# Landing places for the first weights, the filling of the first x, and the order of VectorE's masked copies

**Profile.** One profiled execution on the slowest core, in us unless ns is written; L12 is line 12 of the kernel. 1 busy time (PEld: TensorE's weight loads), 2 busy tenths in 40 slices (PEclk: granted clock), 3 DMA queues, 4 the chain that ended last, 5 costly groups with the idle time before them and its releaser, 6 DMA issues.

```text
span 1031.5 us, 27033 instructions
## 1 busy us (share of the span) xinstructions
PE 953.8 (92%) x11872; PEld 922.7 (89%) x11872; DVE 548.6 (53%) x900; ACT 456.4 (44%) x859; POOL 54.0 (5%) x62
## 2 busy tenths in 40 slices
PE   3647999999989999999999999999999999999998
PEld 3537989888988889899888999999999999999998
DVE  7758558567477566585574443443343433443333
ACT  2343643644634635536445576333333333333332
POOL 2011000000000000000000164000000000000000
PEclk8567999999999999999999999999999999999999
DMA  6154121130130211211200651000000000000000
GB/s 167 43 142 116 25 54 48 25 87 15 31 95 7 68 51 25 54 48 24 58 22 2 216 176 44 1 24 1 23 0 24 0 23 0 23 0 24 1 24 24
DMA packets 15413, 47.29 MB, mean 46 GB/s; under 512 B 2864, under 2 KB 6832, under 8 KB 15312
## 3 DMA queue, kind: packets, MB, share of 16 engines
q1 hardware_dynamic: 12720, 38.21, 13.1%
q0 software_dynamic: 1952, 6.81, 2.1%
q10 hardware_dynamic: 640, 0.72, 0.3%
HBM read 35.71 MB, written 8.85 MB: 43 GB/s over the span
## 4 chain that ended last, share of the span: by engine, by line
PE 82%; DVE 9%; issue 4%; ACT 3%; DMA 1%; DVEq 0%; ACTq 0%
PE psum L1089 37%; PE psum L1102 34%; PE psum L941 4%; DVE blocks L667 2%; DVE arena L613 2%; PE psum L1043 1%; DVE arena L580 1%; ACT expo L411 1%; PE psum L1002 1%; PE psum L903 1%; ACT expo L409 1%; PE psum L950 1%; PE psum L1038 1%; DVE gate L713 1%; DVE x_lo L700 1%
## 5 line engine op out<-in xcount | busy, mean ns | idle before, releaser
L1089 PE MATMUL psum<-x_hi,w_split 128*128 128x384 f32 x1536 | 395.6, 338 | 1.0 <-issue 1.0
L1102 PE MATMUL psum<-g_hi,w_split 128*128 128x384 f32 x1536 | 393.2, 337 | 0.0
L1089 PE MATMUL psum<-x_lo,w_split 128*128 128x384 f32 x768 | 264.9, 345 | 21.2 <-DVE x_lo L700 19.3
L1089 PEld LDWEIGHTS psum<-x_hi,w_split 128*128 128x128 f32 x1536 | 281.9, 189 | 1.2 <-issue 1.1
L1102 PEld LDWEIGHTS psum<-g_hi,w_split 128*128 128x128 f32 x1536 | 278.5, 189 | 0.0
L1102 PE MATMUL psum<-g_lo,w_split 128*128 128x384 f32 x768 | 262.0, 341 | 0.0
L420 ACT ACTIVATE g_hi<-gate 128x384 fp32r<-128x384 f32 x256 | 134.5, 525 | 169.5 <-DVE gate L713 87.0
L718 DVE TENSOR_TENSOR g_lo<-gate,g_hi 128x384 fp32r<-128x384 f32 x256 | 142.8, 558 | 124.1 <-ACT g_hi L420 123.4
L1089 PEld LDWEIGHTS psum<-x_lo,w_split 128*128 128x128 f32 x768 | 144.9, 189 | 25.9 <-DVE x_lo L700 15.2
L711 DVE TENSOR_TENSOR gate<-expo,psum 128x384 f32<-128x384 f32 x128 | 70.9, 554 | 162.8 <-ACT expo L416 162.8
L713 DVE SCALAR_TENSOR_TENSOR gate<-expo,psum 128x384 f32<-128x384 f32 x128 | 70.9, 554 | 150.1 <-ACT expo L411 150.1
(11 more groups left out here) (64 smaller groups left out, 454.4 us busy)
## 6 DMA issues: line engine op xcount, KB each, us to landing
v_sb<-v_tokens_dram SPq DMA_DIRECT2D x8, 576.0 KB, 5.8
staging<-weights_dram POOLq DMA_DIRECT2D x11, 384.0 KB, 4.9
arena<-w_channels_dram SPq DMA_DIRECT2D x14, 288.0 KB, 4.9
arena<-k_channels_dram SPq DMA_DIRECT2D x14, 288.0 KB, 4.2
arena<-r_channels_dram SPq DMA_DIRECT2D x14, 288.0 KB, 4.7
x_scratch<-x_sb SPq DMA_DIRECT2D x7, 576.0 KB, 3.4
arena<-x_scratch SPq DMA_DIRECT2D x1, 4032.0 KB, 12.4
blocks<-weights_dram SPq DMA_DIRECT2D x9, 384.0 KB, 3.5
```

The source lines that it names most:

```text
L1089: mm = pe.matmul(hidden(f), w_tile(f, lo, m * P), xx, start=n == 0, stop=n == 3 * KT - 1)
L1102: mm = pe.matmul(acc(to, m), w_tile(f, lo, (KT + m) * P), gg, start=f == 0 and n == 0, stop=f == NF - 1 and n == 2)
```

**Timings so far.**

- time, median of 3 (lowest to highest): 1036.31 us (1035.52 to 1036.63)
- profiled execution: time, span: 1033.64 us, 1031.5 us
- TensorE busy, of the span: 953.8 us, 92%
- VectorE busy: 548.6 us, 53%
- ScalarE busy: 456.4 us, 44%
- chain that ended last, by engine: TensorE 82%, VectorE 9%, issue 4%, ScalarE 3%, DMA 1%

**Reference program.**

```python
# attention with a decayed state: B=4, H=8, S=768, D=48
for t in range(S):
    cur = np.einsum('bhd,bhe->bhde', u[None] * kt, vt)
    y[:, :, t] = np.einsum('bhd,bhde->bhe', rt, state + cur)
    state = wt[:, :, :, None] * state + np.einsum('bhd,bhe->bhde', kt, vt)
x = y.transpose(0, 2, 1, 3).reshape(B * S, H * D)          # 3072 x 384
h = x @ moe_w_in                                           # 384 x 2048
x = np.where(h > 0.0, h, np.exp(np.minimum(h, 0.0)) - 1.0) @ moe_w_out
h = x @ moe2_w_in
out = (h * (1.0 / (1.0 + np.exp(-1.702 * h)))) @ moe2_w_out
```

**Modification.**

- The weights of the first MLP land in five places instead of three; `expo` and `gate` are the two new ones, each used once. Units 5 and later use the old three in turn.
- The first x is split in three pieces of 384 columns with a semaphore each, and the first `up` waits piece by piece. Its gap rows are filled from three queues: two pieces each on SyncE's and ScalarE's, the third block on GpSimd's.
- In step 0 the banks of `kv` and `y` change places, and `keys_values(0)` and `near(1)` each lose one wait. The first copy of y stands before the tree of step 1.
- At the very start VectorE clears k's halves before w's, and clears two parts of PSUM in place of all of it; `first_level(5, 1)` moves ahead of `first_turn(0)`.
- In step 1 the attention begins one unit of the MLP later (`s=1`); weights 8 to 15 are lowered one at a time.
- In every step each masked copy moves up in VectorE's order, `pick_diag(i + 1, 1)` included, and the tree of the next step moves up in front of unit 13.

```diff
-        w1_raw = [staging[:, 0:WF], staging[:, WF:2 * WF], x2_flat[:, 0:WF]]
+        gate_flat, expo_flat = gate[:].rearrange("p f n -> p (f n)"), expo[:].rearrange("p f n -> p (f n)")
+        w1_raw = [staging[:, 0:WF], staging[:, WF:2 * WF], x2_flat[:, 0:WF], expo_flat, gate_flat]
...
         def kv_banks(i):
+            return (FIRST[0], FIRST[1], FIRST[2]) if is_first(i) else BANKS
+
+        def y_banks(i):
             return (FIRST[3], FIRST[4], FIRST[5]) if is_first(i) else BANKS
-
-        def y_banks(i):
-            return (FIRST[0], FIRST[1], FIRST[2]) if is_first(i) else BANKS
...
+        def w1_place(f):
+
+            return f if f < NW1 else (f - NW1) % 3
+
+        def w1_turn(f):
+
+            return 1 if f < NW1 else (f - NW1) // 3 + 2
+
...
+        def gaps_filled(engine, i):
+
+            if is_first(i):
+                engine.wait_ge(gap_first, 32)
+            engine.wait_ge(gap_low, i * 48 + 32)
+            engine.wait_ge(gap_high, i * 48 + 32)
 
...
-                    for m in range(KT):
+                    for m in range(2 if is_first(i) else KT):
                         sp.dma_start(x_raw[48:64, m, :], y3[16 * m:16 * m + 16, 0, :]).then_inc(gap_low, 16)
...
-                    pool.dma_start(w1_raw[f % NW1], weights1[f]).then_inc(w1_in[f % NW1], 16)
+                    pool.dma_start(w1_raw[w1_place(f)], weights1[f]).then_inc(w1_in[w1_place(f)], 16)
...
                     load(f)
-                for f in range(NW1, NF):
+                for f in range(NW1, 8):
                     pool.wait_ge(wlo_done, f - NW1 + 1)
+                    load(f)
+                pool.wait_ge(xc_done, N_XC)
+                pool.wait_ge(yc_done, N_YC)
+                pool.dma_start(x_raw[48:64, 2, :], y3[32:48, 0, :]).then_inc(gap_high, 16)
+                pool.dma_start(x_raw[112:128, 2, :], y3[96:112, 0, :]).then_inc(gap_high, 16)
+                for f in range(8, NF):
+                    pool.wait_ge(wlo_done, f - 3 + 1)
                     load(f)
                 with pool.Fori(1, STEPS) as i:
...
                     if z == 0 and (type(i) is not int or i > 0):
-                        act.wait_ge(xlo_done, i)
-                        act.wait_ge(gap_low, i * 48)
                         if type(i) is int and i == 1:
-                            act.wait_ge(gap_first, 48)
+                            act.wait_ge(xlo_first, KT)
                         else:
-                            act.wait_ge(gap_high, i * 48 - 48)
+                            act.wait_ge(xlo_done, i - 1)
+                        gaps_filled(act, i - 1)
                     act.activation(tokens(x_raw[:], z), of_heads(i, z, 0, KT), ACT.Copy).then_inc(xc_done, 1)
                     act.activation(tokens(y3[:], z), of_heads(i, z, KT, U), ACT.Copy).then_inc(xc_done, 1)
 
+                def first_split():
+
+                    gaps_filled(act, 0)
+                    for m in range(KT):
+                        act.activation(x_hi[0][:, m * T:(m + 1) * T], x_raw[:, m, :], ACT.Copy).then_inc(xhi_first, 1)
+
                 def split(g, q):
 
-                    act.wait_ge(gap_low, g * 48 + 48)
-                    if is_first(g):
-                        act.wait_ge(gap_first, 48)
-                    else:
-                        act.wait_ge(gap_high, g * 48)
+                    gaps_filled(act, g)
                     act.activation(x_hi[q][:, :], x_raw[:].rearrange("p m n -> p (m n)"), ACT.Copy).then_inc(xhi_done, 1)
 
                 def split2(g, q, last_two=False):
@@ -429,8 +453,8 @@
                     act.activation(x2_sb[:, 0, :], acc(0, 0), ACT.Copy).then_inc(acc_act, 1)
 
                 def w1_high(f):
-                    act.wait_ge(w1_in[f % NW1], 16 * (f // NW1 + 1))
-                    act.activation(w_split[:, 2 * f * WF:2 * f * WF + WF], w1_raw[f % NW1],
+                    act.wait_ge(w1_in[w1_place(f)], 16 * w1_turn(f))
+                    act.activation(w_split[:, 2 * f * WF:2 * f * WF + WF], w1_raw[w1_place(f)],
                                    ACT.Copy).then_inc(whi_done, 1)
 
                 def w2_high(f):
...
-                def step(i, g, q, more=True):
+                def step(i, g, q, more=True, s=0):
+
+                    def higher(f):
+
+                        after = {2: 9, 3: 10, 5: 11, 7: 12, 8: 13, 9: 14, 10: 15}
+                        if is_first(g) and f in after:
+                            w1_high(after[f])
 
                     if type(g) is not int or g > 0:
                         evacuate(g - 1)
-                    for f in range(2, 8):
+                    for f in range(2, 8 + s):
                         whole(g, f)
-                        if type(g) is int and g == 0 and f < 6:
-                            w1_high(2 * f + 5)
-                            if f < 5:
-                                w1_high(2 * f + 6)
-                    elu(g, 8)
+                        higher(f)
+                    elu(g, 8 + s)
                     off32(i, 0)
-                    gate_hi(g, 8)
+                    gate_hi(g, 8 + s)
                     off32(i, 1)
-                    whole(g, 9)
+                    higher(8 + s)
+                    whole(g, 9 + s)
+                    higher(9 + s)
                     for z in range(3):
                         kt_copy(i, z)
-                    whole(g, 10)
+                    whole(g, 10 + s)
                     assemble(i, 0)
                     assemble(i, 1)
-                    whole(g, 11)
+                    whole(g, 11 + s)
                     assemble(i, 2)
                     assemble(i, 3)
-                    whole(g, 12)
+                    whole(g, 12 + s)
                     if more:
                         for u in range(U):
                             bonus(i + 1, u)
-                    elu(g, 13)
+                    whole(g, 13 + s)
                     y_copy(i, 0)
-                    gate_hi(g, 13)
                     y_copy(i, 2)
-                    whole(g, 14)
+                    whole(g, 14 + s)
                     split(g + 1, 1 - q)
-                    whole(g, 15)
+                    for f in range(15 + s, NF):
+                        whole(g, f)
                     for f in range(2):
                         whole(g + 1, f)
...
-                for f in range(3):
+                for f in range(NW1):
                     w1_high(f)
+                for z in range(3):
+                    kt_copy(0, z)
                 act.wait_ge(cleared_b, 1)
                 off32(0, 0)
-                for z in range(3):
-                    kt_copy(0, z)
                 off32(0, 1)
                 for j in range(4):
                     assemble(0, j)
+                for f in range(NW1, 7):
+                    w1_high(f)
                 y_copy(0, 0)
                 y_copy(0, 2)
                 act.wait_ge(xc_done, N_XC)
                 act.wait_ge(yc_done, N_YC)
-                for m in range(KT):
+                for m in range(2):
                     act.dma_start(x_raw[112:128, m, :], y3[64 + 16 * m:80 + 16 * m, 0, :]).then_inc(gap_first, 16)
-                for f in range(3, 6):
-                    w1_high(f)
-                split(0, 0)
+                w1_high(7)
+                first_split()
                 for u in range(U):
                     bonus(1, u)
-                for f in range(6, 7):
-                    w1_high(f)
+                act.wait_ge(wlo_done, NW1)
                 for f in range(2):
                     whole(0, f)
-                for f in range(7, 9):
-                    w1_high(f)
-                step(1, 0, 0)
+                w1_high(8)
+                step(1, 0, 0, s=1)
                 with act.Fori(1, B - 1) as b:
                     step(b * 2, b * 2 - 1, 1)
                     step(b * 2 + 1, b * 2, 0)
...
+                        gaps_filled(dve, i - 1)
                     dve.tensor_copy(tokens(x_raw[:], 1), of_heads(i, 1, 0, KT)).then_inc(yc_done, 1)
                     dve.tensor_copy(tokens(y3[:], 1), of_heads(i, 1, KT, U)).then_inc(yc_done, 1)
 
+                def first_split():
+                    for m in range(KT):
+                        dve.wait_ge(xhi_first, m + 1)
+                        dve.tensor_tensor(x_lo[0][:, m * T:(m + 1) * T], x_raw[:, m, :],
+                                          x_hi[0][:, m * T:(m + 1) * T].bitcast(F32), ALU.subtract).then_inc(xlo_first, 1)
+
                 def split(g, q):
-                    dve.wait_ge(xhi_done, g + 1)
+                    dve.wait_ge(xhi_done, g)
                     dve.tensor_tensor(x_lo[q][:, :], x_raw[:].rearrange("p m n -> p (m n)"),
                                       x_hi[q][:, :].bitcast(F32), ALU.subtract).then_inc(xlo_done, 1)
...
-                    dve.tensor_tensor(w_split[:, at + WF:at + 2 * WF], w1_raw[f % NW1],
+                    dve.tensor_tensor(w_split[:, at + WF:at + 2 * WF], w1_raw[w1_place(f)],
```

(227 more changed lines are left out.)

**Outcome.** Faster: a run takes 2.8% less time than it did.

The changed kernel takes 1005.64 us (median of 4 runs, 1003.23 to 1009.95) against 1035.99 us for the kernel before: ratio 0.9716, 95% interval 0.9698 to 0.9735. That is 30.4 us faster, where 21 us were forecast. The profiled execution took 1003.23 us, its span 1001.2 us; that of the kernel before took 1033.64 us, its span 1031.5 us.

A forecast was written before the change was run, and what follows sets the result against it. The prediction took TensorE, busy for 92% of the span, to bound the kernel, so removing its idle time is the gain. Terms of 6 + 4 + 11 = 21 us gave 1015 us, range 1006 to 1025 us.

The forecast's parts named there:

- the 10 us forecast for it: At the start: 6 us for an earlier first layer-one product and 4 us for TensorE's idle time behind it.
- The term for the later steps: Steps mixing attention with the first MLP: removing TensorE's waits for x's low part and masked copies, 11 of 14.8 us.
- The list of waits: Later steps: TensorE waits 6.6 us for the low part of x, 4.7 and 3.5 us for masked copies, together 14.8 us.
- the allowance for growth and gap transfers: Later steps: growth and gap transfers still stand before the same products, so only 11 of 14.8 us was taken.
- That each of the masked copies could move without a new wait: Later steps: growth in front already awaits the levels each masked copy needs, so the new order adds no wait.
- The first product of the first MLP at 56 us instead of 62: Start: five places, x in three, gaps from three queues and x's copy ahead of the tree bring it forward 6 us.
- 4 us for one weight per unit and one unit of the MLP ahead of the first level: Behind the first product: these two moves take back 4 us of TensorE's 7.7 us idle in two 10 us stretches.
- The feared way to a slower kernel: Masked copies delay gates every step, gap transfers land later at the start: about 1040 us; slower by over 0.2%, chance 0.03.

**Why the forecast had the right sign and was a third too small.**

The kernel gained 30.4 us where 21 us were forecast; 1005.64 us lies just under the low end of the stated range, 1006 us. The main cause of the measured gain is the order of VectorE's work beside TensorE, and most of it lies in the six later intervals between steps, not at the start. With the masked copies and the tree put back in the later steps, the gain over the kernel before shrinks from 30.4 to 9.7 us; with that new order alone in the kernel before, 19.0 of the 30.4 us are already there (1015.38 us). What is left for the start, 11.4 us, is near the 10 us forecast for it.

- **The term for the later steps** was forecast at 11 us, out of 14.8 us of waits, and the new order alone measured 19.0 us. This is the step that failed, in two ways. The list of waits was too short: it was read from 180 us on, which leaves out most of one of the six intervals that the order acts on (another 2.2 us of the same waits, between 123.7 and 180 us), and it left out 1.3 us in which the transposition of k waits for masked copies. With these there were 18.3 us of waits to remove. The order alone brings 3.7 us from step 1 to step 2 and 14.1 us in the five steps after. And the allowance for growth and gap transfers that would still stand before the same products was not needed: of the waits for masked copies nothing is left, and of 6.6 us of waits for the low part of x 1.2 us. Beyond the waits, the same matmuls took 2.1 us less busy time over the five steps (335.8 us before, 333.6 us after, 336.0 us with the order put back); why was not tested. That each of the masked copies could move without a new wait, since the growth in front of it already awaits the same level, was right: put back alone they cost 12.1 us, and the tree put back alone cost 7.5 us.
- **The first product of the first MLP at 56 us instead of 62, worth 6 us:** the size was right (54.8 us, 7.3 us earlier), partly by luck, since the cause named for it was not the one at work. The forecast credited the five landing places, the three pieces and the three queues. With three places the kernel takes 1004.60 us, with one piece and two queues 1006.28 us, against 1005.20 us for the changed kernel beside them. What does it is that VectorE makes the low parts of the first weights ahead of the states and of the copy of y: with three places and those low parts later, ScalarE waits 7.08 + 1.85 + 1.43 us for weights ahead of the first split, the product starts at 63.7 us and the time is 1011.29 us (6.5 us of gain lost). Whether five places would stand in for that order was not tried.
- **4 us for one weight per unit and one unit of the MLP ahead of the first level:** two opposite effects taken as one. Old masked copies and paired weights, put back in step 1 alone, cost 9.8 us (1014.62 us): with pairs ScalarE waits 3.92 and 4.27 us for the second weight to land while the next unit stands behind it, and level 3 waits 9.7 us. That kernel doesn't part the pairs from the masked copies by its time; in its trace at most 3.1 of the 9.7 us are due to the copy's place and two low parts ahead of it. The unit ahead, on the other hand, costs: without it the kernel takes 1000.23 us, 5.0 us less. With it only one unit is left after the attention's output to cover the split of the next x, TensorE waits 3.2 us there, and behind it the granted clock is 0.77 and 0.50 in the two executions profiled (135 to 140 us). Without the unit ahead and with the growth for level 1 moved forward as well, the kernel takes 994.50 us.
- **The feared way to a slower kernel**, masked copies in a row delaying the gates, didn't happen: TensorE's waits for a gate are 0.9 us over the five steps, before and after. VectorE is busy for 228 of 341 us there, and the gates have room.

The pieces, each measured by undoing it, come to 20.7 + 9.8 + 6.5 - 5.0 = 32.0 us, near the 30.4 us measured, but the sum is no proof: those of the start are not independent. The first product of keys and values of step 1 is 11.5 us earlier than before, and undoing the order of step 1 alone takes all of it away (123.9 us), undoing the order of the first low parts 8.0 us of it (120.2 us, with three places). The exchange of PSUM banks and the smaller clearing change nothing that shows (1005.93 us), although the first products of keys and values start 2.5 us earlier with them: the outputs wait for the assembled scores anyway (3.5 us).

The gap transfers are the part of the start that stayed. They move 24 KB and took 2.50 us on the chain. The Trainium skill, "DMA: Bandwidth & Descriptors", section on the anatomy of one DMA issued from GpSimd, gives about 2.0 us of fixed cost per transfer, which doesn't shrink with size; the trace agrees, with a median of 1.9 us from issue to landing for the two that GpSimd issues. The same transfers took 2.0 us from SyncE's queue and 2.5 us from ScalarE's.

**What to carry to other kernels.**

Before adding buffers to hide a transfer, look at what frees the ones that are there: a release placed a few instructions earlier in the freeing engine's order did here what two more landing places were meant to do. Don't put two waits for transfers in a row in an engine that has a pipeline's next stage behind them; with one per unit TensorE was busy all the time from 80 to 100 us here. When an order recurs in every step, read its waits over whole steps and count the steps, from the same event to the same event, and after shifting one stage against another look at both ends of the shift, since what it fills at one end it can uncover at the other.

**What the runs showed that had not been expected.**

- A wait's name is the last link, not its cause. In the kernel with paired weights 9.7 us were put down to a masked copy, and two waits of ScalarE for transfers (3.92 and 4.27 us) stood behind most of it. A wait of 5.23 us that the chain called "issue" vanished when the growth of r and k was moved forward.
- In the changed kernel the chain has 2.75 us of "issue" in the middle of level 1, between two of its matmuls (L971 are the matmuls of the levels, L1132 those of `down`):

```profile
71.74 1.14 PE psum L971 x66
72.87 2.75 issue
75.62 0.32 PE psum L971 x2
75.94 3.18 PE psum L1132 x9
```

The transfers of that stretch include two packets on the instruction queue, among those of w and of a weight. A late load of instructions would fit, but no run tested it. A second profiled execution shows the same gap (2.38 us). What follows is clear: the nine matmuls of `down` take 3.18 us behind it in place of 1.56 us. The granted clock from 70 to 80 us averages 0.66 of full speed, between the levels of 1.2 and 2.4 GHz (0.5 and 1), and TensorE was idle for 2.09 and 2.75 us in it. The Trainium skill, "TensorE: Matmul & The Clock Gate", part on the clock gate, says that the throttled state is the default and that activity releases it; the trace agrees, since in the fastest kernel (994.50 us, without the unit ahead and with the growth earlier), which has no such idle time there, the granted clock from 70 to 80 us is 1.00.
- That stretch in the fastest kernel (length, then each engine's busy us, the granted clock third from last):

```profile
70.00:80.00 10.00, 9.72 (x145) 9.10 (x143) 9.27 (x12) 4.68 (x9) 1.08 (x2) 1.00 0.28 82
```
